# Two 64-row matmuls on the two halves of the array in place of two 128-row ones, and block loops written out

**Trace summary.** How to read it: one execution, slowest core, us unless ns; L and a number is a source line. 1 busy time by engine, 2 the same in 40 slices (tenths; PEclk the granted TensorE clock), 3 DMA queues, 4 the chain that set the end, 5 groups by cost and what they waited for, 6 DMA issues and landing times.

```text
span 2438.1 us, 53109 instructions
## 1 busy us (share of the span) xinstructions
PE 2254.7 (92%) x22288; PEld 2047.0 (84%) x22288; DVE 739.3 (30%) x1165; ACT 444.3 (18%) x723; POOL 474.0 (19%) x684
## 2 busy tenths in 40 slices
PE   1688888867999999999999999999999999999999
PEld 1688787856888888889999999999999999999998
DVE  6455644211222222152222222222222222222222
ACT  0121212211222222111111111111111111111111
POOL 2434442205322222432030020110200300300000
PEclk9988988977999999889999999999999999999999
DMA  3455544312000000101010010010100100100000
GB/s 78 95 107 94 110 90 92 61 37 60 19 13 13 17 4 0 40 23 34 0 48 0 2 45 0 17 30 0 38 10 0 47 0 0 39 0 0 11 22 32
DMA packets 216458, 81.01 MB, mean 33 GB/s; under 512 B 181120, under 2 KB 200576, under 8 KB 216320
## 3 DMA queue, kind: packets, MB, share of 16 engines
q1 hardware_dynamic: 160016, 71.10, 12.2%
q10 hardware_dynamic: 56304, 7.87, 2.0%
HBM read 66.34 MB, written 12.58 MB: 32 GB/s over the span
## 4 chain that ended last, share of the span: by engine, by line
PE 74%; issue 13%; POOL 5%; DVE 3%; DMA 2%; SPq 2%; ACT 1%; ACTq 0%; POOLq 0%; DVEq 0%
PE pair L1625 32%; PE pair L1637 29%; PE pair L1335 12%; POOL h_lo L720 3%; DVE ruv L998 1%; DMA stage<-in_moe_w_dram 1%; SPq L422 1%; DVE q_ex L958 0%; PE pair L1606 0%; POOL tt L674 0%; DMA a_raw<-in_a_T_dram 0%; ACT uv_s L785 0%; POOL tt_tmp L669 0%; DVE x_bk L993 0%; PE pair L1427 0%
## 5 line engine op out<-in xcount | busy, mean ns | idle before, releaser
L1637 PE MATMUL pair<-e_dn,h_hi 128*128 128x320 f32 x3072 | 681.2, 309 | 6.0 <-DVE h_lo L1252 6.0
L1625 PE MATMUL pair<-x_hi,e_up 128*128 (+1 forms) x1920 | 627.0, 392 | 0.0
L1637 PEld LDWEIGHTS pair<-e_dn,h_hi 128*128 128x128 f32 x3072 | 530.2, 188 | 36.2 <-issue 6.9
L1252 DVE SCALAR_TENSOR_TENSOR h_lo<-pair,h_hi 128x512 fp32r<-128x512 f32 x384 | 265.5, 692 | 961.6 <-ACT h_hi L927 961.3
L1637 PE MATMUL pair<-e_dn,h_lo 128*128 128x320 f32 x1536 | 475.1, 309 | 0.0
L1625 PE MATMUL pair<-x_lo,e_up 128*128 (+1 forms) x1152 | 454.5, 395 | 0.0
L927 ACT ACTIVATE h_hi<-pair 128x512 fp32r<-128x512 f32 x384 | 229.9, 599 | 1147.8 <-PE pair L1625 1147.8
L1625 PEld LDWEIGHTS pair<-x_hi,e_up 128*128 128x128 f32 x1920 | 361.6, 188 | 66.3
L1637 PEld LDWEIGHTS pair<-e_dn,h_lo 128*128 128x128 f32 x1536 | 288.8, 188 | 0.0
L1625 PEld LDWEIGHTS pair<-x_lo,e_up 128*128 128x128 f32 x1152 | 217.0, 188 | 33.7
L639 POOL CAST e_up<-stage 128x512 fp32r<-128x512 f32 x48 | 29.4, 613 | 860.6 <-PE pair L1637 831.9
(11 more groups left out here) (153 smaller groups left out, 2132.9 us busy)
## 6 DMA issues: line engine op xcount, KB each, us to landing
stage<-in_moe_w_dram SPq DMA_DIRECT2D x96, 128.0 KB, 2.6
stage<-in_moe_w_dram SPq DMA_DIRECT2D x64, 160.0 KB, 2.9
w_ext<-in_w_T_dram SPq DMA_DIRECT2D x48, 80.0 KB
w_chk<-in_w_dram SPq DMA_DIRECT2D x16, 240.0 KB, 3.1
x_raw<-in_b_T_dram SPq DMA_DIRECT2D x24, 160.0 KB
x_raw<-in_k_T_dram SPq DMA_DIRECT2D x24, 160.0 KB
a_raw<-in_a_T_dram SPq DMA_DIRECT2D x24, 160.0 KB
uv_s<-in_v_dram ACTq DMA_DIRECT2D x48, 80.0 KB, 3.3
```

What stands on the lines that cost most here:

```text
L1252: dve.scalar_tensor_tensor(out=h_lo[:, fc % 2, :], in0=h_bank[fc % 4][:, :], scalar=0.0, in1=h_hi[:, fc % 2, :].bitcast(F32), op0=ALU.max, ...
L1625: last = pe.matmul(bank[:, :], weights[:, wt, cols], x[:, xt, at], start=(i == 0), stop=(i == len(parts) - 1))
L1637: last = pe.matmul(acc_bank[j][:, 0:DM], h[:, fc % 2, cols], weights[:, part, fc, :], start=(fc == 0 and i == 0), stop=(fc == chunks - 1 a ...
```

**Old kernel.**

| what | value |
|---|---|
| time, median of 3 (lowest to highest) | 2429.74 us (2424.62 to 2445.13) |
| the profiled execution: its own time, its span | 2439.78 us, 2438.1 us |
| TensorE matmul, busy in the span | 2254.7 us (92%) |
| VectorE, ScalarE, GpSimd, busy | 739.3, 444.3, 474.0 us |
| mean granted TensorE clock (1.00 is 2.4 GHz) | 0.957 |
| chain that ended last, shares by line | L1625 (up) 32%, L1637 (down) 29%, L1335 (stage 1) 12% |
| 1100 to 2100 us (stage 3) | TensorE busy 1000 of 1000 us, granted clock 1.00 |
| relu to `h_hi`, 128x512, one pass of ScalarE | 599 ns |

**Reference program.**

```python
# stage 1: a recurrent attention over 768 steps, (4, 8, 768, 40) -> x of (3072, 320)
# stage 2
xn = x / rms * rms_g
x = (silu(xn @ w_gate) * (xn @ w_val)) @ w_out         # 320 -> 1536 -> 320
# stage 3
P = exp(x @ w_gate2 - max)                             # (3072, 8), then 8 rounds of
...                                                    # row and column normalisation
for e in range(8):
    h = np.maximum(x @ w1[e], 0.0)                     # 320 -> 1024
    out += P[:, e:e + 1] * (h @ w2[e])                 # 1024 -> 320
```

**Patch.** The up product keeps 7 of its 8 matmuls. The eighth, `x_lo` of the last 64 rows, is taken out and done for two up products together in `up_rest`: one matmul on array rows 0 to 63 for the first bank, one on rows 64 to 127 for the second, each with only the high part of the weights that lies in its half (the low-times-low product that the 128-row form also added is gone). To have the high part in either half, the low part of the weights is written to the other half for every second weight matrix of stage 2 and, in stage 3, for every second group of 128 columns, by two subtractions of GpSimd where there was one. In stage 3 TensorE now does two up products, then the two down products of the pair before; in stage 2 both banks of a unit are signalled after its pair of half matmuls. TensorE's loops over blocks are written out in both stages, so `x`'s columns are constants; the loop over pairs of experts stays. The same lists of half slices also serve the other pieces, unchanged in what they write.

```diff
@@ split_piece (GpSimd)
-                if lo is None:
-                    lo, src, hi = hi[REST:P], src[REST:P], hi[REST:P]
-                pool.tensor_tensor(lo, src, hi.bitcast(F32), ALU.subtract).then_inc(split_step, 1)
+                for to, rows, cols in lo:
+                    last = pool.tensor_tensor(to, cols(src)[rows], cols(hi)[rows].bitcast(F32), ALU.subtract)
+                last.then_inc(split_step, 1)
...
+            up_pieces = [(dst, t, low) for dst, low in ((wg_up[0], slice(REST, P)), (wv_up[0], slice(0, REST)),
+                                                        (wg_up[1], slice(REST, P)), (wv_up[1], slice(0, REST)))
+                         for t in range(3)]
...
@@ split_expert (GpSimd)
+                            dst = e_up[par][:, 4, cols]
+                            parts = dst, [(even_of(dst)[up], up, even_of), (odd_of(dst)[low], low, odd_of)]
...
@@ TensorE
             def up(bank, weights, fc, blk):
...
-                at = bass.ds(BT * blk, BT)
-                parts = [(0, 0, x_hi), (0, 0, x_lo), (1, 1, x_hi), (1, 1, x_lo), (2, 0, x_hi), (3, 1, x_hi),
-                         (4, 2, x_hi), (4, 2, x_lo)]
+                at = slice(BT * blk, BT * (blk + 1))
+                parts = [(0, 0, x_hi), (0, 0, x_lo), (1, 1, x_hi), (1, 1, x_lo), (2, 0, x_hi), (3, 1, x_hi), (4, 2, x_hi)]
                 for i, (wt, xt, x) in enumerate(parts):
-                    last = pe.matmul(bank[:, :], weights[:, wt, cols], x[:, xt, at],
-                                     start=(i == 0), stop=(i == len(parts) - 1))
-                return last
+                    mm(bank[:, :], weights[:, wt, cols], x[:, xt, at], start=(i == 0), stop=False)
+
+            def up_rest(banks, weights, fcs, blk, signal):
+                at = slice(BT * blk, BT * (blk + 1))
+                for low, (bank, weight, fc) in enumerate(zip(banks, weights, fcs)):
+                    rows = slice(REST * low, REST * (low + 1))
+                    mm(bank[:, :], weight[rows, 4, fc * P:(fc + 1) * P], x_lo[rows, 2, at], start=False)\
+                        .then_inc(signal, 1)
...
-                        up(h_bank[2 * par], wg_up[2 * i // FC1], i % (FC1 // 2), blk).then_inc(bank_full, 1)
-                        up(h_bank[2 * par + 1], wv_up[2 * i // FC1], i % (FC1 // 2), blk).then_inc(bank_full, 1)
+                        half, fc = 2 * i // FC1, i % (FC1 // 2)
+                        two = h_bank[2 * par:2 * par + 2]
+                        up(two[0], wg_up[half], fc, blk)
+                        up(two[1], wv_up[half], fc, blk)
+                        up_rest(two, (wg_up[half], wv_up[half]), (fc, fc), blk, bank_full)
...
-            blocks(pe, mlp)
+            for blk in range(NB):
+                mlp(blk, 2 if blk == 0 else BODY * blk, blk > 0, blk < NB - 1)
...
-            def expert_up(par, fc, blk, unit):
-                pe.wait_ge(unit_lo, unit + 1)
-                up(h_bank[fc % 4], e_up[par], fc, blk).then_inc(unit_full, 1)
+            def expert_ups(par, fc, blk, unit):
+                for k in range(2):
+                    pe.wait_ge(unit_lo, unit + 1 + k)
+                    up(h_bank[(fc + k) % 4], e_up[par], fc + k, blk)
+                at = fc % 4
+                up_rest(h_bank[at:at + 2], (e_up[par], e_up[par]), (fc, fc + 1), blk, unit_full)
...
             with pe.Fori(0, E // 2) as pair:
...
-                    with pe.Fori(0, NB - 1) as blk:
-                        unit = base + FC2 * blk
-                        for fc in range(1, FC2):
-                            expert_up(par, fc, blk, unit + fc)
-                            expert_down(par, fc - 1, NB * e + blk, unit + fc - 1)
...
+                    for blk in range(NB):
+                        unit = FC2 * NB * e + FC2 * blk
+                        for fc in range(0, FC2, 2):
+                            if fc + 2 < FC2:
+                                expert_ups(par, fc + 2, blk, unit + fc + 2)
+                            elif blk + 1 < NB:
+                                expert_ups(par, 0, blk + 1, unit + FC2)
+                            elif par == 0:
+                                weights_ready(e + 1)
+                                expert_ups(1, 0, 0, unit + FC2)
+                            for k in range(2):
+                                expert_down(par, fc + k, NB * e + blk, unit + fc + k)
```

More of the change, by code:

```diff
@@ L640, in split_piece, with whole_of, even_of, odd_of @@
                 pool.wait_ge(split_step, steps + 1)
-                if lo is None:
-                    lo, src, hi = hi[REST:P], src[REST:P], hi[REST:P]
-                pool.tensor_tensor(lo, src, hi.bitcast(F32), ALU.subtract).then_inc(split_step, 1)
+                for to, rows, cols in lo:
+                    last = pool.tensor_tensor(to, cols(src)[rows], cols(hi)[rows].bitcast(F32), ALU.subtract)
+                last.then_inc(split_step, 1)
                 pool.wait_ge(split_step, steps + 2)
-            def up_parts(dst, t, cols):
-                if t < 2:
[L648 to L655, removed]
+            def whole_of(x):
+                return x
+            def even_of(x):
+                return x.rearrange("p (j o n) -> p j o n", o=2, n=P)[:, :, 0, :]
+            def odd_of(x):
+                return x.rearrange("p (j o n) -> p j o n", o=2, n=P)[:, :, 1, :]
+            up_pieces = [(dst, t, low) for dst, low in ((wg_up[0], slice(REST, P)), (wv_up[0], slice(0, REST)),
+                                                        (wg_up[1], slice(REST, P)), (wv_up[1], slice(0, REST)))
+                         for t in range(3)]
+            def split_up(n):
+                dst, t, low = up_pieces[n]
+                if t < 2:
+                    hi, lo = dst[:, t, :], [(dst[:, 2 + t, :], slice(0, P), whole_of)]
+                else:
+                    hi, lo = dst[:, 4, :], [(dst[low, 4, :], low, whole_of)]
+                split_piece(n % 2, n // 2 + 1, 2 * n, stage[:, n % 2, 0:FH], hi, lo)
             def solve(n):
@@ L705, in split_down @@
                             stage[:, n % 2, 0:2 * DM].rearrange("p (c n) -> p c n", n=DM),
-                            wo_dn[:, 0, 2 * c:2 * c + 2, :], wo_dn[:, 1, 2 * c:2 * c + 2, :])
+                            wo_dn[:, 0, 2 * c:2 * c + 2, :], [(wo_dn[:, 1, 2 * c:2 * c + 2, :], slice(0, P), whole_of)])
             def rms(blk):
@@ L737, in split_expert @@
                         src = stage[:, i % 2, 0:F2 // 2]
-                        parts = up_parts(e_up[par], i // 2, cols)
+                        t, up, low = i // 2, slice(REST, P), slice(0, REST)
+                        if t < 2:
+                            parts = e_up[par][:, t, cols], [(e_up[par][:, 2 + t, cols], slice(0, P), whole_of)]
+                        else:
+                            dst = e_up[par][:, 4, cols]
+                            parts = dst, [(even_of(dst)[up], up, even_of), (odd_of(dst)[low], low, odd_of)]
                     else:
@@ L741, in split_expert @@
                         src = stage[:, i % 2, 0:2 * DM].rearrange("p (c n) -> p c n", n=DM)
-                        parts = e_dn[par][:, 0, c:c + 2, :], e_dn[par][:, 1, c:c + 2, :]
+                        parts = e_dn[par][:, 0, c:c + 2, :], [(e_dn[par][:, 1, c:c + 2, :], slice(0, P), whole_of)]
                     split_piece(i % 2, NPIECE1 // 2 + NPIECE2 // 2 * e + i // 2 + 1,
@@ L1700, in expert_down, with weights_ready @@
                 down(e_dn[par], fc, FC2, lambda j: pe.wait_ge(acc_added, TPB * blk + j + 1), unit_used)
+            def weights_ready(e):
+                pe.wait_ge(split_step, 2 * (NPIECE1 + NPIECE2 * (e + 1)))
             with pe.Fori(0, E // 2) as pair:
+                weights_ready(2 * pair)
+                expert_ups(0, 0, 0, FC2 * NB * 2 * pair)
                 for par in range(2):
                     e = 2 * pair + par
[L1705 to L1708, removed]
-                    with pe.Fori(0, NB - 1) as blk:
-                        unit = base + FC2 * blk
-                        for fc in range(1, FC2):
-                            expert_up(par, fc, blk, unit + fc)
-                            expert_down(par, fc - 1, NB * e + blk, unit + fc - 1)
[L1714 to L1723, removed]
+                    for blk in range(NB):
[10 more added lines that the diff above has]
+                                expert_down(par, fc + k, NB * e + blk, unit + fc + k)
 _INS = ['r', 'k', 'v', 'w', 'a', 'b', 'r_T', 'k_T', 'v_T', 'w_T', 'a_T', 'b_T', 'v_S',
```

**Predicted.** TensorE was taken as the bound in stage 3 and, but for block ends, stage 2. Shape changes giving back the saved slot (+7 us) and silu's later start (+4 us) on 2429.7 us made about 2440 us, range 2395 to 2478.

**Outcome.** The edit cost 1.7% of the run time.

The kernel became slower: 2483.01 us, median of 4 (2474.7 to 2487.42), against 2433.55 us for the kernel before in 4 executions; the ratio is 1.0169, with a 95% interval of 1.0135 to 1.0203. The profiled execution took 2474.7 us, its span is 2473.0 us.

The account below looks back on a forecast made before the run.

Parts of the forecast that it names:

- TensorE is the bound, so its stream sets the time: Stage 3, and stage 2 but for its block ends: TensorE is the bound, so shortening its stream shortens the kernel.
- The halves run together, so a pair saves one slot, 60 us at best: Up products of stages 2 and 3: one 0.229 us slot saved in each of 264 pairs, at best 60 us.
- The 0.015 us that the prediction added for a later start of the second half: Each pair of half matmuls: the second half's offset adds about 0.015 us to the pair's cost.
- A change of shape costs 0.12 us, two of them 0.24 us, which just gives the slot back: Around each pair's halves: 128 rows to 64 and back costs 0.24 us; with offset, less slot, +7 us in all.
- Weight loads that were hidden stand open, 0.2 us per change of shape, about 2484 us: After each shape change, 128-column weight loads stand open: +50 us, with silu's 4 us 2484 us.
- the strongest way to slower: The weight-load case after shape changes in stages 2 and 3, 2484 us; slower by over 1% had chance 0.28.
- silu's later start costs 4 us: Stage 2 block ends: silu starts after both banks, last down product waits one ScalarE pass longer, 6 x 0.6 us.
- Written-out loops lie off the path: TensorE's block loops in both stages: writing them out costs nothing, and the loops showed no gap to remove.
- Pairing fits beside the down products: Stage 3: relu and `h_lo` of a pair still fit beside the down products; no time was added.
- Its likeliest outcome, no change beyond 1%: Whole kernel: about 2440 us, within 1% of the time before, chance 0.48.
- the branch that was given a chance of 0.28: Whole kernel: slower by over 1%, chance 0.28.

Follow-up runs that it names:

- the run with the loop: Changed kernel with 128-row closing matmuls and a loop over the first five blocks of an expert in stage 3; 2431.67 us, ratio 0.9971 to the kernel before.
- full rows alone: Changed kernel with both closing matmuls given all 128 rows again, pairing, order, signals and written-out loops kept; 2441.61 us, ratio 1.0028 to the kernel before.

**Why the prediction held only at the edge of its range, and which of its terms was mis-sized.**

The main cause of the 1.7% is the change of the array's row shape: going from 128-row to 64-row matmuls and back costs about 0.39 us per pair of up products, the pair saves one slot (the distance of two matmul starts) of 0.229 us, and that happens 264 times, 192 of them in stage 3 and 72 in stage 2. With only the 128-row form put back in the same order and loops, the kernel took 2441.6 us, 1.0028 of the kernel before (0.9996 to 1.0059); stages 2 and 3, which had grown by 48.9 us, lost 43.5 us of it.

- *TensorE is the bound, so its stream sets the time.* Right. In stage 3, 0.16 us more per pair times 192 is 31 us; the stage grew by 35.7 us (where the rest comes from stands below).
- *The halves run together, so a pair saves one slot, 60 us at best.* Right. Both halves have the same start and end, and with the second one left out a pair of units stayed at 7.34 us. The 0.015 us that the prediction added for a later start of the second half stands in no row; no such offset shows in the stamps, to 0.01 us. The Trainium skill, "TensorE: Matmul & The Clock Gate", in Part 3 on packing small matmuls, says that matmuls on different row groups run concurrently at about 4 ns per further tile; the trace agrees, as the two halves start at most 0.01 us apart in its rows.
- *A change of shape costs 0.12 us, two of them 0.24 us, which just gives the slot back.* This is the term that was mis-sized. The two cost 0.39 us here, and with both halves done twice, without further changes of shape, a pair rose by only 0.23 us. The 0.12 us had been read in stage 1 between groups of small 64-column matmuls, from 64*64 to 32*32, and carried over to 128-column weights and 512-column streams, and it was read from one group's start to the next's, which leaves out what comes later: 0.10 us of the 0.39 appears only between the first and the second matmul after the change back. The same 0.10 us appears where TensorE starts again after an idle gap without any change of shape (at a jump back of the loop in the changed kernel, 1402.05 to 1402.38 us, 0.33 us from the first 512-column matmul to the second), so this part fits a stream that has run empty.
- *Weight loads that were hidden stand open, 0.2 us per change of shape, about 2484 us.* Offered as the strongest way to slower, it comes close in size: 0.2 us per change against the 0.39 us measured for two. That its sum meets the measured 2483.0 us within 1 us is in part luck, as it took 50 us for the pairs, where 43.5 us were measured, and had no term for the loops and the pairing below. The trace also shows the load queue idle for 0.35 and 0.24 us around the halves, with the first load stamped at the start of its own matmul instead of the one before. The Trainium skill, "TensorEngine Tiling (Array Packing)", section Key Properties, says that changing the tiling mode drains TensorE; the trace fits that, at 0.39 us for the two changes, but shows no drain as such. Whether the loads are late because the array drains, or the array waits because the loads are late, no run here tells apart.
- *silu's later start costs 4 us.* Right in direction: the wait before the last down product of a block grew from 10.6 to 13.1 us in sum, by 2.5 us.
- *Written-out loops lie off the path.* Wrong, in a small term. The pair loop's body became so long that each of its three jumps back left TensorE idle for about 2 us, and the granted clock of the 8 us around two of them was 0.79. With 128-row matmuls in both, a loop over blocks in place of written-out blocks took 10.5 us off stage 3.
- *Pairing fits beside the down products.* Right, and it gained something that was not forecast. With 128-row matmuls and the loop, where the pairing and its signals are what is left of the change in stage 3, the kernel took 0.9971 of the time before (0.9946 to 0.9996), and its stage 3 was 7.8 us shorter. About half of that is the stream itself: over long stretches of stage 3 two units took 7.187 us before (324 units from 1133.20 to 2297.43 us) and 7.166 us when paired (163 pairs from 1115.29 to 2283.39 us), about 4 us in 192 pairs. Another 2.8 us is at the beginning, where TensorE's wait for the first `h_lo`, behind the row and column normalisation, fell from 6.0 us to 3.2 us in two waits, with four up products ahead of the first down product in place of two.

The late part of the price could have been read before the change. Stage 2's sums of squares already went to 64 rows and back with 128-column weights, and after them the second 512-column matmul follows by 680.49 - 680.16 = 0.33 us where it is else 0.23 us:

```profile
679.85 0.38 PE L1606 MATMUL pair<-ones,xn_w 64*128 64x1 f32 x2
680.16 0.50 PE L1625 MATMUL pair<-x_hi,wg_up 128*128 x1
680.49 0.40 PE L1625 MATMUL pair<-x_lo,wg_up 128*128 x1
```

In sum for stages 2 and 3: +43.5 us from the changes of shape, +10.5 us from written-out blocks in stage 3, -7.8 us from pairing there, +2.7 us of the rest in stage 2, about as much as the longer wait there: 49 us. The small terms come from one trace each; the run with the loop, whose stage 2 is the same as that with full rows alone, has +0.5 us there in place of +2.7 us, so about 2 us of each is not settled.

The prediction held narrowly. The measured 2483.0 us lies 5 us above the upper end of its range, 2478 us; by the measured ratio the time is 2429.74 x 1.0169 = 2470.8 us on the base that the prediction started from, and that lies inside. Its likeliest outcome, no change beyond 1%, did not come: the time lies 43 us above the likeliest value, in the branch that was given a chance of 0.28, because the term that decides the sign was taken at 0.24 us instead of 0.39 us per pair.

**What to carry to other kernels.**

Two half-height matmuls on the two row halves do run for the price of one, but in a stream of full-height ones each excursion to the half-height shape has a fixed price, here 0.39 us or 1.7 slots of 512 columns, while a further pair inside the shape cost 0.23 us. An estimate from that: one pair per excursion loses 0.16 us, two pairs (four whole matmuls replaced) would gain 0.07 us, so it pays only where several pairs can be collected, which here would need more PSUM banks filled at once. Price a change of shape as the growth of a whole period of the stream, not as one gap, and keep loop bodies short where nothing forces them open.

**What the runs showed of the hardware that was not expected.**

- The price of a change of shape is spread over three distances (0.09, 0.20 and 0.10 us more than the usual step), the last of them after the first full-height matmul has already started.
- A jump back over the written-out body of two experts (96 units) left TensorE idle for 1.8 to 2.2 us each time; with a loop over the blocks, no jump shows a gap. The instruction queue moved 3.03 MB in 185 packets, 1.84 MB in 112 before.
- Stage 1, with the same work on TensorE, took from 532.9 to 546.9 us in six profiled executions, so that comparing stages showed what single spans (2438.1 to 2473.0 us, +34.9 us) understated by 14 us.
